# Value products of six blocks in the array's other quarters, pooled values in half-wide products, and the low half of w3 taken by GpSimd

## The diff under test

Four things change in the attention steps.

1. The local values. A product of 64 keys by 64 columns needs one quarter of the 128 x 128 array, given by the rows (keys) and columns (head). Before, head h used rows and columns of its own number in every block. Now, for six of the ten blocks the two heads stand in each other's place in the probabilities and in the values; the first four steps of the loop over blocks issue four products, one in each quarter, and the last two issue two. The output border between the two banks moves from position 288 to 344.
2. The pooled values. Three products with 128 columns, the heads' values side by side with zeros between them, become four with 64 columns: 96 rows for each head, and 48 rows for each. GpSimd adds them in one instruction in place of four. The local products are now ahead of the pooled ones.
3. The low half of w3 goes from VectorE to GpSimd for all but the last three halves.
4. Masked scores go into a tile of their own, `sc`, of one buffer, which the mask of the next pair may write once the exponentials of this one are done. The token sums move from steps 10, 12, 13 and 14 to 14 and 15, the first weights' halves from steps 7 to 11 to the drain, and `totals_down` behind `take_w3o`.

```diff
...
-    HALF = S // 2
-    assert OWN[NB // 2] == HALF and max(NQ) <= BW and HALF % POOL == 0
+    CUT = 2 * (NG // 2 + 1)
+    BORDER = OWN[CUT]
+    PARTS = ((0, BORDER), (BORDER, S - BORDER))
...
-        vd = sb("vd", [KC, 2, 3, 2 * D], where=att)
+        vd = sb("vd", [KC, 2, 3, D], where=att)
...
+        sc = sb("sc", [P, NG, 2, BW])
...
-        SUMS = (5, 9)
-        HIGHS = (7, 9)
-        EXTRA = {9: ("weights", 0), 10: ("tokens", 0), 11: ("tokens", 1), 12: ("tokens", 2), 13: ("tokens", 3),
-                 14: ("weights", 1)}
+        SUMS = (8, 12)
+        TOKENS = {14: (0,), 15: (1, 2, 3)}
...
+            def w3_low(q):
+                pool.wait_ge(w3_hi, q + 1)
+                m4 = slice(4 * (q % 2), 4 * (q % 2) + 4)
+                nc.gpsimd.tensor_tensor(w3t[:, 1, m4, :].rearrange("p m c -> p (m c)"), wn[:, q % 2, :],
+                                        w3t[:, 0, m4, :].rearrange("p m c -> p (m c)").bitcast(F32),
+                                        ALU.subtract).then_inc(w3_lo, 1)
...
-                    for h, rows, a in ((0, slice(0, KA), 0), (0, slice(0, KB), 1), (1, slice(0, KA), 2)):
-                        e = nc.gpsimd.tensor_tensor(vd[rows, u, a, h * D:(h + 1) * D], vt[rows, a, 0:D],
-                                                    vt[rows, a, D:2 * D], ALU.add)
-                    e.then_inc(vd_low, 1)
-                    pool.wait_ge(vd_low, s + 1)
-                    nc.gpsimd.tensor_tensor(vd[GAP:KC, u, 1, D:2 * D], vt[GAP:KC, 1, 0:D], vt[GAP:KC, 1, D:2 * D],
-                                            ALU.add).then_inc(vd_ready, 1)
+                    nc.gpsimd.tensor_tensor(vd[:, u, :, :], vt[:, :, 0:D], vt[:, :, D:2 * D], ALU.add
+                                            ).then_inc(vd_ready, 1)
...
+                for q in splits_of(s):
+                    w3_low(q)
                 pool.wait_ge(inv_l, s + 1)
...
                 if last:
                     w3_high(HALVES - 3)
+                    first_weights_high(0)
+                    first_weights_high(1)
                     copy_pt()
...
-                after(dve, p_turned, 3 * (s - 1))
+                after(dve, exp_l, s)
+                after(dve, exp_s, s)
...
-                for q in splits_of(s):
-                    w3_low(q)
-                if s in EXTRA:
-                    kind, n = EXTRA[s]
-                    if kind == "tokens":
-                        dve.wait_ge(x_ready, 2 * 2 * HP)
-                        token_sum(0, n)
-                    else:
...
-                if 0 < s < PAIRS - 1:
+                for n in TOKENS.get(s, ()):
+                    dve.wait_ge(x_ready, 2 * 2 * HP)
+                    token_sum(0, n)
+                if s < PAIRS - 1:
                     mask_local(s + 1)
-                if s < PAIRS - 1:
                     min_local(s + 1)
-                totals_down(s)
                 for q in halves_of(s):
                     if q % 2 == 1:
                         take_w3o(q // 2)
+                totals_down(s)
...
-                    for a in range(3):
-                        e = nc.tensor.matmul(ps[:, pO, 0:SD], vd[:, w, a, :], ptd[:, a, :],
-                                             start=(a == 0), stop=(a == 2))
+                    for a, rows, h in ((0, slice(0, KA), 0), (2, slice(0, KA), 1),
+                                       (1, slice(0, KB), 0), (1, slice(GAP, KC), 1)):
+                        e = nc.tensor.matmul(ps[h * D:(h + 1) * D, pO, 0:SD], vd[rows, w, a, :], ptd[rows, a, :],
+                                             start=a != 1, stop=a == 1)
...
-                    for cross in range(2):
-                        for m in range(NB // 2):
-                            for h in range(2):
-                                half = h ^ cross
-                                j = NB // 2 * half + m
-                                rows = slice(h * BW, (h + 1) * BW)
-                                at, q0 = OWN[j] - half * HALF, OWN[j] - QS[j]
-                                e = nc.tensor.matmul(ps[h * D:(h + 1) * D, pP + half, at:at + NQ[j]],
+                    for m in range(CUT):
+                        for j in (m, m + CUT):
+                            for h in range(2 if j < NB else 0):
+                                part, n = j // CUT, h if j >= CUT else 1 - h
+                                rows = slice(n * BW, (n + 1) * BW)
+                                at, q0 = OWN[j] - PARTS[part][0], OWN[j] - QS[j]
+                                e = nc.tensor.matmul(ps[h * D:(h + 1) * D, pP + part, at:at + NQ[j]],
                                                      vw[rows, w, j, :], pt[rows, j, q0:q0 + NQ[j]],
                                                      start=True, stop=True)
...
```

More of the change, by code:

```diff
@@ L47, in attention_then_mlps @@
     REACH = POOL - 1
-    OWN = [0] + [a + REACH for a in KS[1:]]
+    OWN = [0] + [a + REACH for a in KS[1:-1]] + [KS[-2] + REACH + BW - 2 * REACH]
     NQ = [b - a for a, b in zip(OWN, OWN[1:] + [S])]
     QS = OWN[:-1] + [S - BW]
-    HALF = S // 2
-    assert OWN[NB // 2] == HALF and max(NQ) <= BW and HALF % POOL == 0
+    CUT = 2 * (NG // 2 + 1)
+    BORDER = OWN[CUT]
+    PARTS = ((0, BORDER), (BORDER, S - BORDER))
+    assert max(NQ) <= BW and BORDER % POOL == 0 and S - BORDER <= BORDER <= BANK
     assert all(KS[j] <= max(OWN[j] - REACH, 0) and min(OWN[j] + NQ[j] + REACH, S) <= KS[j] + BW for j in range(NB))
@@ L108, in attention_then_mlps @@
         w3t = sb("w3t", [P, 2, MT, P], F32R, where=att)
-        vd = sb("vd", [KC, 2, 3, 2 * D], where=att)
+        vd = sb("vd", [KC, 2, 3, D], where=att)
+        sb("hold4", [P, 6 * D], where=att)
         ptd = sb("ptd", [KC, 3, SD], where=att)
@@ L149, in attention_then_mlps @@
         vt = sb("vt", [KC, 3, 2 * D])
-        sb("hold2", [P, 1024 - 80 - 42 - 28 - 6 * D])
+        sc = sb("sc", [P, NG, 2, BW])
         ps = ctx.enter_context(nc.psum_tensor("ps", [P, 8, BANK], F32))
@@ L175, in attention_then_mlps @@
         added_d, added_l, inv_d, inv_l = sem("added_d"), sem("added_l"), sem("inv_d"), sem("inv_l")
-        vt_ready, vd_low, vd_ready, norm_d, norm_l = sem("vt_ready"), sem("vd_low"), sem("vd_ready"), sem("norm_d"), sem("norm_l")
+        vt_ready, vd_ready, norm_d, norm_l = sem("vt_ready"), sem("vd_ready"), sem("norm_d"), sem("norm_l")
         w3_hi, w3_lo, w3_mul, w3o_hi, w3o_lo = (
@@ L363, in _ @@
                 pool.wait_ge(consts, 2 + n)
-            nc.gpsimd.memset(vd[:, :, :, :], 0.0).then_inc(blank, 1)
             nc.gpsimd.memset(prob_d[:, :, :, :, :], 0.0).then_inc(blank, 1)
-            pool.wait_ge(blank, 2)
+            pool.wait_ge(blank, 1)
             def weight_sum(k, i):
@@ L384, in shift_local @@
                 pool.wait_ge(low_l, s + 1)
-                late = prob[:, u, LATE:NG, :, :].rearrange("p g h k -> p (g h) k")
+                late = sc[:, LATE:NG, :, :].rearrange("p g h k -> p (g h) k")
                 nc.gpsimd.tensor_tensor(late, late, low[:, u, 2 * LATE:10, None].broadcast_to([P, 10 - 2 * LATE, BW]),
                                         ALU.subtract).then_inc(shifted, 1)
+            def w3_low(q):
[4 more added lines that the diff above has]
+                                        ALU.subtract).then_inc(w3_lo, 1)
             def step(s):
@@ L415, in step @@
                 pool_values()
-                if s == 0:
-                    shift_local(0)
                 if SUMS[0] <= s < SUMS[0] + 4:
                     weight_sum(0, s - SUMS[0])
+                for q in splits_of(s):
+                    w3_low(q)
                 pool.wait_ge(inv_l, s + 1)
@@ L425, in step @@
                 normalise_down()
+            shift_local(0)
             for s in range(PAIRS):
@@ L501, in exps_local @@
                     act.wait_ge(low_l, s + 1)
+                    after(act, p_turned, 3 * (s - 2) + 2)
                     for g in range(LATE):
                         for h in range(2):
-                            pr, n = prob[:, u, g, h, :], 2 * g + h
-                            e = nc.scalar.activation(pr, pr, ACT.Exp, bias=low[:, u, n:n + 1], scale=-1.0,
-                                                     accum_out=tot[:, u, n, 0:1])
+                            n, to = 2 * g + h, 2 * g + 1 - h
+                            e = nc.scalar.activation(prob[:, u, g, 1 - h, :], sc[:, g, h, :], ACT.Exp,
+                                                     bias=low[:, u, n:n + 1], scale=-1.0, accum_out=tot[:, u, to, 0:1])
                     e.then_inc(exp_l, 1)
@@ L510, in exps_late @@
                     act.wait_ge(shifted, s + 1)
-                    late = prob[:, u, LATE:NG, :, :].rearrange("p g h k -> p (g h k)")
-                    nc.scalar.activation(late, late, ACT.Exp, scale=-1.0).then_inc(exp_s, 1)
+                    late, to = (t.rearrange("p g h k -> p (g h k)") for t in (sc[:, LATE:NG, :, :], prob[:, u, LATE:NG, :, :]))
```

(62 more changed lines are left out.)

## What the kernel has to compute

```python
def _attn_ref(q, k, v):                      # each (4, 8, 576, 64)
    q_d, k_d, v_d = (t.reshape(B, H, 144, 4, D).mean(axis=3) for t in (q, k, v))
    out_d = sm_attn(q_d, k_d, v_d)           # softmax attention over 144 pooled positions
    out_up = np.repeat(out_d, 4, axis=2)
    mask = np.abs(pos[:, None] - pos[None, :]) < 4
    scores = np.where(mask, scale * q @ k.T, -1e9)
    out_local = softmax(scores) @ v          # each position sees 7 neighbours
    return out_up + out_local

def _moe_ref(x, w1, w2, w3, w_out):          # x (2304, 512)
    return (((x @ w1) * (x @ w2)) @ w3) @ w_out   # w_out (1024, 512)

def _moe2_ref(x, w_in, w_out):
    h = x @ w_in
    return (h * sigmoid(h)) @ w_out
```

## Baseline

| what | before |
| --- | --- |
| median of 3 runs | 807.96 us |
| profiled execution's own time | 807.54 us |
| its span | 805.8 us |
| TensorE busy | 790.7 us (98%) |
| VectorE busy | 597.3 us (74%) |
| ScalarE busy | 347.7 us (43%) |
| GpSimd busy | 267.3 us (33%) |
| granted TensorE clock | 1.00 |
| first product of the part behind attention | 141.7 us |

### Profiler output for the unedited kernel

One profiled execution on the slowest core, in us unless ns is written; L12 is line 12 of the kernel. 1 busy time (PEld: TensorE's weight loads), 2 busy tenths in 40 slices (PEclk: granted clock), 3 DMA queues, 4 the chain that ended last, 5 costly groups with the idle time before them and its releaser, 6 DMA issues.

```text
span 805.8 us, 13920 instructions
## 1 busy us (share of the span) xinstructions
PE 790.7 (98%) x5401; PEld 713.1 (88%) x5401; DVE 597.3 (74%) x952; ACT 347.7 (43%) x791; POOL 267.3 (33%) x341
## 2 busy tenths in 40 slices
PE   7999999999999999999999999999999999999998
PEld 6778888899998999999999898898889889888987
DVE  6998995767687676777678676779677679857644
ACT  6878877422344324432354333254223334433321
POOL 7788765422322331332213131113123113212100
PEclk9999999999999999999999999999999999999999
DMA  9857632110111111011121211223231122413102
GB/s 323 267 162 247 203 124 82 53 53 29 51 53 30 50 52 53 28 53 53 29 100 60 96 58 53 78 80 114 69 93 65 53 75 72 142 53 87 45 0 79
DMA packets 23041, 69.84 MB, mean 87 GB/s; under 512 B 2496, under 2 KB 2496, under 8 KB 22976
## 3 DMA queue, kind: packets, MB, share of 16 engines
q1 hardware_dynamic: 22976, 68.95, 26.3%
HBM read 64.23 MB, written 4.72 MB: 86 GB/s over the span
## 4 chain that ended last, share of the span: by engine, by line
PE 87%; DVE 9%; issue 1%; ACT 1%; DMA 1%; POOL 1%; SPq 0%; DVEq 0%; ACTq 0%; POOLq 0%
PE ps L1035 43%; PE ps L1093 25%; PE ps L1064 13%; PE ps L1115 3%; DVE qkd L741 1%; DVE prob L752 1%; DVE low L760 1%; DVE r L810 1%; DVE tr L704 1%; PE ps L1190 1%; DMA vg<-in_vg 1%; DVE lowd L766 1%; DVE w3t L733 1%; DVE x L795 1%; PE ps L1176 1%
## 5 line engine op out<-in xcount | busy, mean ns | idle before, releaser
L1035 PE MATMUL ps<-xb,wa 128*128 128x384 f32 x2016 | 405.2, 338 | 0.5 <-DVE mu L863 0.5
L1035 PEld LDWEIGHTS ps<-xb,wa 128*128 128x128 f32 x2016 | 355.1, 188 | 22.8 <-DVE mu L863 1.5
L380 POOL TENSOR_TENSOR rw<-rw 128x256 f32<-128x256 f32 x192 | 169.0, 901 | 451.0 <-DMA rw<-in_sets 337.6
L863 DVE TENSOR_TENSOR mu<-ps,mu 128x384 f32<-128x384 f32 x132 | 73.2, 555 | 121.2 <-PE ps L1035 120.4
L1064 PE MATMUL ps<-g,r 128*128 128x512 f32 (+1 forms) x576 | 124.9, 338 | 1.9 <-issue 1.9
L604 ACT ACTIVATE a<-a 128x384 f32<-128x384 f32 x72 | 37.9, 526 | 188.3 <-DVE a L863 188.3
L1093 PE MATMUL ps<-w2h_even,g 128*128 128x512 f32 x432 | 113.2, 394 | 0.0
L1093 PE MATMUL ps<-w2h_odd,g 128*128 128x512 f32 x432 | 112.5, 393 | 0.0
L710 DVE TENSOR_TENSOR wa<-rw,wa 128x1024 fp32r<-128x1024 f32 x96 | 106.8, 1113 | 3.6 <-ACT wa L443 3.5
L1064 PEld LDWEIGHTS ps<-g,r 128*128 128x128 f32 x576 | 97.7, 188 | 10.5 <-issue 2.5
L1093 PEld LDWEIGHTS ps<-w2h_odd,g 128*128 128x128 f32 x432 | 79.9, 188 | 11.9
(11 more groups left out here) (79 smaller groups left out, 727.5 us busy)
## 6 DMA issues: line engine op xcount, KB each, us to landing
rw<-in_sets SPq DMA_DIRECT2D x48, 512.0 KB, 3.5
w2r<-in_w_out SPq DMA_DIRECT2D x24, 512.0 KB, 3.5
qk<-in_qk SPq DMA_DIRECT2D x16, 576.0 KB, 6.6
vg<-in_vg SPq DMA_DIRECT2D x16, 336.0 KB, 4.3
vw<-in_vw SPq DMA_DIRECT2D x16, 320.0 KB, 3.2
out<-osb SPq DMA_DIRECT2D x18, 256.0 KB, 2.3
wn<-in_w SPq DMA_DIRECT2D x16, 256.0 KB, 4.5
raw<-in_w_out SPq DMA_DIRECT2D x2, 1024.0 KB, 12.3
```

The source lines that it names most:

```text
L380: nc.gpsimd.tensor_tensor(blocks[:, o, :], blocks[:, a, :], blocks[:, b, :], op).then_inc(done, 1)
L863: nc.vector.tensor_tensor(o, half_bank(k, i), term, ALU.add).then_inc(sum_ready, 1)
L1035: e = nc.tensor.matmul(ps[:, (k + i) % 2, 0:TH], wa[:, k % 2, l, A_SLOT[i], a * P:(a + 1) * P], xb[:, i, r, a, :], start=(i in (0, 1, 4) a ...
```

## Measured

About level: a run takes 0.29% less time than it did.

The kernel after takes 805.24 us, the median of 7 runs (803.39 to 807.59), against 807.69 us before in the same runs (807.01 to 808.65). The ratio is 0.9971, with a 95% interval from 0.9957 to 0.9985: 2.4 us less, where 6.5 us less was forecast. The profiled execution took 805.16 us with a span of 803.3 us. Before, the time varied by 1.6 us between runs; after, by 4.2 us.

A forecast was written before the change was run, and what follows sets the result against it. Attention was taken as VectorE bound in steps 2 to 5, then TensorE bound, later VectorE turning TensorE bound. Gains of 1.9 and 6 us less 1.5 lost make about 6.5 us: 801.5 us, between 798.5 and 806.0.

The forecast's parts named there:

- The sum: Whole of attention: 1.9 us less in steps 3 to 5, 6 less in nine steps, 1.5 lost at the end; about 6.5.
- TensorE's part: Attention steps: local values 0.5 us less, pooled values 0.93 to about 0.62; a TensorE step falls from 7.6 to 6.8 us.
- The middle steps: Nine steps up to the mask of the last pair: TensorE bound, 69.6 us falls to 63.5, 6 less.
- The early steps: Steps 3 to 5: VectorE bound, each 0.63 us shorter, 1.9 us in all.
- GpSimd's list: Attention steps: GpSimd takes over about 1.3 us, gives back some 0.9 on pooled values, stays just inside a step.
- The end: Step 15: three token sums, near 4.9 us, stand ahead of the copy of w3o; 1.5 us taken as lost.
- The strongest case for the other side: Half-wide products don't overlap, GpSimd delays probabilities: steps stay 7.6 us, end costs 3 us, 809 us; chance of slower 0.08.

## Review

### Why the prediction was right about the steps and wrong about the time

**The main causes.** Attention falls into three parts here, marked by the start of VectorE's minimum over the local scores of a pair of heads, one in each step: up to that of pair 6, nine steps from there to that of the last pair, and the end, up to the first product behind attention. The sum had them gain 1.9, gain 6.1 and lose 1.5 us. In the profiled executions they lost 0.5, gained 5.8 and lost 3.1 us, together 2.2 in place of 6.5. So the steps came as forecast, and two losses took the rest.

At the end, three token sums of VectorE are packed into the last step, ahead of the low half of w3 @ w_out (w3o), for which TensorE waits. TensorE stood still for 3.3 us at 120.7 us and then ran at half clock (granted 0.62 from 124.0 to 128.5 us). Near 30 us, TensorE stood still for 2.75 us between two products of one list and then ran at half clock for 6.8 us. This is the larger part of the miss, 2.4 us against 1.6.

With the sums alone put back, one each into steps 10, 12, 13 and 14 as before the change, and all the rest of the change kept, the kernel took 801.29 us, a ratio to before of 0.9923 (0.9909 to 0.9937) in place of 0.9971 (0.9957 to 0.9985): 3.9 us less. In the traces 1.9 us of this are the sums' (the end took 22.4 us in place of 25.2, the nine steps 64.8 in place of 63.9), and 1.9 us lie ahead of pair 6, where both kernels have the same lists and the one with the sums put back had no stretch at half clock.

**TensorE's part, right in its sum.** The prediction took 0.5 us a step from using four quarters of the array for the local values and 0.3 from half-wide products for the pooled ones. The traces show 1.30 to 0.69 us and 0.93 to 0.79: 0.75 in all where 0.8 was forecast, but 0.6 from the first and 0.14 from the second. The pooled products were to fall to two thirds and fell to 0.85 of their time. That the sum came out is in part luck. The page "TensorEngine Tiling (Array Packing)" of the Trainium skill, section Tiling Modes, says that different tiles can load weights and multiply in parallel; by this the traces agree, 0.69 us against 1.30 for products of the same size. With the same products ordered so that only two quarters work at a time, they took 1.09 us and eight middle steps 57.9 us in place of 56.3.

**The middle steps, right, by a slightly different limit.** Nine steps were to fall from 69.6 to 63.5 us and fell from 69.7 to 63.9. A step bound by TensorE takes 6.8 us as forecast. Every second takes 7.3, since VectorE makes the low half of w3o only after it has masked and reduced, and TensorE waited for it five times, 2.3 us in all, besides the long wait at the end.

**The early steps, the first step that failed.** The prediction took VectorE's relief of 0.63 us a step, 1.9 us in steps 3 to 5, as the gain there, with no term for a standstill or for half clock. The kernel after was 1.9 us ahead at the minimum of pair 4, before the relief could count for much, and 0.5 us behind at that of pair 6. Between them TensorE stood still for 2.75 us and ran at half clock for 6.8 us. What half clock costs is in the rows: the five groups from 32.68 to 39.73 us took 7.1 us, and groups of the same kinds at full clock take 4.0 us, 3.1 less. It isn't there in each execution profiled: with the same lists up to pair 6, its minimum starts at 50.42 and 50.27 us in the two kernels with half clock ahead of it, and at 48.50 and 48.16 us in the two without, against 49.90 before. All four have the standstill. So with the standstill but without half clock the gain up to there is 1.4 to 1.7 us, near the forecast 1.9, and half clock takes some 2 us of it. With the low half of w3 back on VectorE the kernel took 806.24 us, a ratio 0.0014 higher than the change, about 1 us, with intervals that overlap, and its middle steps weren't longer (56.35 us for eight, against 56.33). So most of the work taken from VectorE was off the path.

**GpSimd's list, right.** It was to stay just inside a step and did: between 57 and 105 us it is busy 42.2 of 48 us, and TensorE doesn't wait for it there.

**The end, the second step that failed.** The prediction saw the three sums, priced them rightly at 4.9 us (118.48 to 123.29 us), saw that they stand ahead of the low half of w3o, and then took only 1.5 us as lost. The trace shows 3.1 us (25.2 us from the last minimum to the first product, before 22.1), and 2.7 against the kernel with the sums spread. Two terms were missing. VectorE's list in the last step had only some 1.6 us of slack ahead of the low half of w3o, by an estimate: 4.9 us of sums less 3.3 of wait. And a standstill of TensorE is paid again as half clock: six products that take 1.66 us took 2.18 in the first group behind it. The Trainium skill, page "TensorE: Matmul & The Clock Gate", section "What's actually happening", has it that "the default state is throttled, and activity releases the throttle"; the traces here agree in direction, as the granted clock is at half behind standstills of 2.75, 3.3, 2.94 and 3.90 us. But it isn't so behind each: one of 2.32 us near 31 us, with the sums spread, and one of 2.59 us there, with the sums behind the pooled totals, were followed by no drop (granted 1.00 from 24 to 44 us in both), and one of 1.87 us, with the low half of w3 on VectorE, by one (granted 0.79 from 34 to 40 us).

**No place at the end would do.** Behind the pooled totals of the last step, the sums made TensorE wait 2.94 us for the outputs of pair 14, and the kernel took 806.11 us. In the drain they made it wait 3.90 us for a low half of w3, and it took 806.61 us. Only with the sums spread over earlier steps did TensorE's longest wait from 112 to 140 us fall to 0.7 us.

**The strongest case for the other side** was that half-wide products would not overlap and GpSimd would delay the probabilities, so that each step stays at 7.6 us, and that the end costs 3 us. The first two didn't happen (the pooled products gained 0.14 us of the 0.3 forecast); the cost of the end did, 3.1 us. The forecast of 801.5 us was met by another kernel, the one with the token sums spread (801.29 us). That is partly luck, as half of its advantage lies in the clock near 30 us.

**What stays open.** TensorE's standstill of 2.75 us at 29.7 us lies between two products of one list that wait on nothing. A standstill of 1.8 to 3.1 us is behind product instruction 38 of 40 in six kernels with the full load at the start, and in none of the three with 1 MB less to load. The kernel with the sums in the drain had a second one, of 2.10 us at 39.8 us, and its early stretch at half clock came behind that one. In the kernel after, the DMA share is 1.03 to 1.05 from 16 to 30 us, and two packets on the instruction queues fall into the stretch. This fits instructions of TensorE that came late behind data, but it doesn't show it: which engine those packets were for, no view shows, and the kernel with the load taken away has three such packets from 26 to 33 us and no standstill. The Trainium skill, page "Runtime: NRT & Kernel Launch", section "Instruction fetch mechanics", has instructions come over a DMA queue of the sequencer's own, in blocks, at a cost "mostly hidden"; if this standstill is such a fetch, it wasn't hidden here.

Why half clock follows the standstill in one execution and not in another is open too. All seven executions of the kernel after have a mean granted clock of 0.993 to 0.996. The 3.4 us at half clock at its end lower that mean by 0.002, so each of them has more at half clock than that. The five with the sums spread have 0.998 to 1.000, and the twelve with the sums behind the pooled totals 0.991 to 1.000. What the standstill alone is worth isn't settled either. With the sums spread and the clock full in both profiled executions, the minimum of pair 6 starts at 48.50 us with the load and at 46.93 without. Over all executions, taking the load away gave 2.2 us with the sums packed (803.38 us) and 0.5 us, not resolved, with the sums spread (801.31 against 801.29 us).

### What to carry to other kernels

When work is moved off an engine in the steady state, look at where the rest of its list goes: slack in the middle of a pipeline is worth more than a place at the end, where the other engines drain and each wait is on the path. Token sums of 0.9 to 2.0 us each cost 0.9 us in all when they were spread over earlier steps, and 2.7 us when packed at the end. If moving a block of work only exchanges one wait for another of the same length, as happened twice here, the list is too long there, and the block has to leave the stretch. And price a standstill of TensorE with the rows at half clock that may stand behind it. Before a difference between two kernels is put down to an edit, see where in the traces it lies: here half of 3.9 us lay ahead of the first step that the edit touches.

### What the runs showed of the hardware that wasn't expected

- VectorE and GpSimd stretch each other. In the kernel after three token sums of one shape took 0.93, 2.02 and 2.01 us, while beside them GpSimd's subtraction took 1.87 us in place of 1.28 and its normalisation of the local probabilities 1.98 in place of 1.26. With the sums behind the pooled totals they took 0.92, 0.95 and 0.95 us, while GpSimd's normalisation of the pooled probabilities took 3.51 us in place of 1.15. The Trainium skill, page "SBUF — State Buffer", section "SBUF: two separate sides", states that the two share a port pair, which one of them holds for a whole instruction while the other blocks, if both read SBUF and VectorE's instruction has two inputs there; by this the traces agree. The second sum ended 0.81 us after GpSimd's subtraction (121.35 and 120.54 us) and the third 0.81 us after its normalisation (123.29 and 122.48), about the length of a sum. So some 2 us of the 4.9 us of sums, an estimate, were waits for GpSimd: 4.8 us in all there, 2.8 with the sums behind the pooled totals.
- The times spread more: 1.6 us between runs before, 4.2 us after. In the run with the sums spread, the granted clock of the five executions was 0.998 to 1.0 and the spread 2.8 us; in the kernel after it was 0.993 to 0.996.
- Two orders of the same forty instructions, each on two quarters at a time, took 1.30 and 1.09 us a step. No run here tells why.
